# A fused attention, soft-MoE and MLP kernel: the first transfer of w1 goes behind row 19 instead of behind row 4

### Which function is being tuned?

```python
# 1. retention: q, k, v are (4, 8, 768, 64); per head a decayed running state
for t in range(S):
    state = gamma * state + einsum('bhd,bhe->bhde', k[:, :, t], v[:, :, t])
    y[:, :, t] = scale * einsum('bhd,bhde->bhe', q[:, :, t], state)
x = y.transpose(0, 2, 1, 3).reshape(3072, 512)
# 2. soft MoE: 8 experts, 4 slots each; w1 is (8, 512, 1024), w2 is (8, 1024, 512)
logits = x @ phi
slot_input = softmax(logits, over tokens).T @ x
slot_out[e] = relu(slot_input[e] @ w1[e]) @ w2[e]
x = softmax(logits, over slots) @ slot_out
# 3. MLP: w_in is (512, 2048), w_out is (2048, 512)
h = x @ w_in
out = (h * sigmoid(1.702 * h)) @ w_out
```

### What does the change do?

The list of rows behind which a transfer of w1 is issued is written out. Row 4 is no longer in it and row 19 is; as the fifteen transfers keep their order, the transfer that stood behind row 4 now stands behind row 5, and so on up to row 18's, which stands behind row 19. Behind rows 20, 21 and 22 stand the same transfers as before.

```diff
+W1_AFTER = [5, 6, 8, 9, 10, 12, 13, 14, 16, 17, 18, 19, 20, 21, 22]
...
             for g in range(RING, TILES):
                 load(g)
-                for i in range(((g - 4) * 15 + 19) // 20, ((g - 3) * 15 + 19) // 20):
-                    load_w1(i)
+                if g in W1_AFTER:
+                    load_w1(W1_AFTER.index(g))
```

### What does the profiler show before the change?

One profiled execution on the slowest core, in us unless ns is written; L12 is line 12 of the kernel. 1 busy time (PEld: TensorE's weight loads), 2 busy tenths in 40 slices (PEclk: granted clock), 3 DMA queues, 4 the chain that ended last, 5 costly groups with the idle time before them and its releaser, 6 DMA issues.

```text
span 444.7 us, 10606 instructions
## 1 busy us (share of the span) xinstructions
PE 433.4 (97%) x4378; PEld 377.5 (85%) x4378; DVE 248.9 (56%) x438; ACT 215.4 (48%) x428; POOL 249.4 (56%) x317
## 2 busy tenths in 40 slices
PE   8799999999999999999999999999999999999996
PEld 8688887878743356787899999999999999999996
DVE  1244736446472067899664747474746464646463
ACT  1133333333323046785566565656565656565651
POOL 2534435444110002998487676868686868686861
PEclk9699999999999999999999999999999999999999
DMA  8999999999999996000010101010101010101011
GB/s 296 373 342 384 407 401 414 415 358 415 336 396 422 420 413 282 1 24 25 1 49 1 49 0 50 1 49 0 49 1 49 0 49 1 49 1 47 2 49 48
DMA packets 15920, 74.14 MB, mean 167 GB/s; under 512 B 2048, under 2 KB 2176, under 8 KB 9856
## 3 DMA queue, kind: packets, MB, share of 16 engines
q1 hardware_dynamic: 15584, 72.95, 41.4%
q10 hardware_dynamic: 288, 0.51, 0.4%
HBM read 67.16 MB, written 6.29 MB: 165 GB/s over the span
## 4 chain that ended last, share of the span: by engine, by line
PE 85%; DMA 6%; DVE 6%; SPq 1%; ACT 1%; issue 0%; DVEq 0%
PE bank L926 45%; DMA ring<-in_qkv_dram 6%; PE bank L522 5%; PE bank L830 5%; PE bank L550 5%; PE bank L734 3%; PE bank L778 3%; PE bank L852 3%; PE bank L911 3%; PE bank L575 2%; PE bank L536 2%; DVE glo L1394 2%; PE bank L565 2%; DVE wtlo L1389 2%; PE bank L584 1%; PE bank L687 1%
## 5 line engine op out<-in xcount | busy, mean ns | idle before, releaser
L1101 ACT ACTIVATE z<-bank 128x512 f32<-128x512 f32 x95 | 56.8, 598 | 97.0 <-PE bank L830 97.0
L988 ACT ACTIVATE ghi<-z 128x512 fp32r<-128x512 f32 (+2 forms) x177 | 93.5, 573 | 3.2 <-POOL z L491 2.5
L926 PE MATMUL bank<-wthi,glo 128*128 128x256 f32 x320 | 90.6, 283 | 0.0
L926 PE MATMUL bank<-wtlo,ghi 128*128 128x256 f32 x320 | 90.6, 283 | 0.0
L926 PE MATMUL bank<-wthi,ghi 128*128 128x256 f32 x320 | 90.6, 283 | 0.0
L1407 DVE TENSOR_TENSOR glo<-z,ghi 128x384 fp32r<-128x384 f32 x80 | 47.6, 595 | 76.8 <-POOL z L491 76.8
L488 POOL TENSOR_TENSOR z<-z 128x256 f32<-128x256 f32 x80 | 85.8, 1072 | 6.3
L926 PE MATMUL bank<-whi,ghi 128*128 128x256 f32 x240 | 67.9, 283 | 0.0
L926 PE MATMUL bank<-wlo,ghi 128*128 128x256 f32 x240 | 67.9, 283 | 0.0
L926 PE MATMUL bank<-whi,glo 128*128 128x256 f32 x240 | 67.9, 283 | 0.0
L486 POOL TENSOR_TENSOR z<-z 128x128 f32<-128x128 f32 x80 | 41.6, 520 | 46.6 <-ACT z L1101 45.7
(11 more groups left out here) (168 smaller groups left out, 692.9 us busy)
## 6 DMA issues: line engine op xcount, KB each, us to landing
ring<-in_qkv_dram SPq DMA_DIRECT2D x18, 1024.0 KB, 7.8
w1a<-in_w_dram SPq DMA_DIRECT2D x15, 1024.0 KB, 9.9
w<-in_w_dram SPq DMA_DIRECT2D x10, 1024.0 KB, 10.7
w<-in_w_dram SPq DMA_DIRECT2D x12, 512.0 KB, 8.0
out_dram<-ot SPq DMA_DIRECT2D x23, 256.0 KB, 2.0
ring<-in_qkv_dram SPq DMA_DIRECT2D x8, 512.0 KB, 6.9
win<-in_w_in_dram SPq DMA_DIRECT2D x4, 1024.0 KB, 14.5
wraw<-in_w_out_dram SPq DMA_DIRECT2D x8, 512.0 KB, 15.8
```

The costliest lines, as they stand in the source:

```text
L926: last = pe.matmul(to, left, right, start=(opens and f == 0 and i == 0), stop=(f == HP - 1 and i == 2), skip_group_check=True)
L988: return nc.scalar.activation(dst, src, ACT.Copy)
L1101: nc.scalar.activation(z[n % 4][:, 0:4, :].rearrange("p a t -> p (a t)"), bank[:, 0, :], ACT.Gelu_apprx_sigmoid).then_inc(gated, 1)
```

### What were the times without the change?

| what | before |
|---|---|
| median of three runs | 443.38 us |
| the profiled execution: time, span | 446.5 us, 444.7 us |
| TensorE busy, share of the span | 433.4 us, 97% |
| VectorE, ScalarE, GpSimd busy | 248.9, 215.4, 249.4 us |
| chain of waits: TensorE, transfers of rows | 85%, 6% |
| transfers of rows (1024 KB), issue to landing, median | 7.8 us |
| transfers of w1 (1024 KB), issue to landing, median | 9.9 us |

### What was predicted before the run?

DMA engines full and TensorE nearly full while the rows run, so only TensorE's waits for rows can change; 0 to 0.8 us gained and 0 to 1.2 us of new waiting gave 443.6 us, range 441.8 to 445.6.

### What happened to the run time?

About level: a run takes 0.34% more time than it did.

Over 22 runs of each, the median went from 443.16 us to 444.75 us, a ratio of 1.0034 (95% interval 1.0018 to 1.0050). The change made the kernel slower by a third of a per cent, about 1.5 us.

The account below looks back on a forecast made before the run.

Parts of the forecast that it names:

- taking the transfer away: Rows 5 to 19: a megabyte less behind row 4 helps the rows that follow, a gain of 0 to 0.8 us.
- the return: Rows 20 to 23: the megabyte behind row 19 lands them up to 1.9 us later, 0 to 1.2 us of new waiting.
- The queue was thus nearly drained when row 5 was issued.: DMA queue before row 5, issued at 21.16 us: engines 45% idle to 22 us; without the megabyte it drains 2.5 us earlier.
- lagging DMA engines carry a backlog from row 4 on: Faster case, about 442 us: waits at 74.31 and for early rows go, and row 20 still arrives in time.

### Why was the prediction right in its range, and where its reasons failed?

The forecast was no difference over 1%, at 443.6 us between 441.8 and 445.6. The time came out at 444.75 us against 443.16 us, inside that range and clearly slower by 0.34% (0.18 to 0.50%). The main cause of the slowdown is the megabyte that is missing early in the DMA queue, not its return in front of row 20: with the first transfer of w1 behind row 5 instead of row 4, and each next one a place later, the DMA engines moved 344 GB/s instead of 405 from 18 to 34 us, one megabyte less. Six runs in which a transfer was taken away early (five times the one behind row 4, once the one behind row 5), with 13.6 to 14.0 MB moved by 40 us in their profiles, lay 0.27 to 0.35% above the kernel before, wherever the megabyte came back: behind row 15, behind row 19, behind row 23 or not at all. Three that kept it, with 14.8 to 15.0 MB, lay within 0.1%: the kernel before again, one with an extra transfer in front of row 20 alone, and one with the first transfer behind row 3. A fourth, with the first transfer put behind row 5 as a second one, had 14.8 MB too and lay 0.19% above (0.04 to 0.35%), which the volume by 40 us does not explain.

That the number came out in range is partly luck. The forecast was a sum of two terms, and each was off: taking the transfer away was to gain 0 to 0.8 us, and where that alone was done the kernel took 445.29 us, 0.28% or about 1.2 us more; the return was to cost 0 to 1.2 us, and where that alone was done no cost could be measured.

- *Taking the megabyte away behind row 4 gains 0 to 0.8 us, as there is little waiting between row 5 and row 19.* Wrong in its sign, as said: 0.28% slower (0.01 to 0.54%).
- *"The queue was thus nearly drained when row 5 was issued."* This is the step that failed. It was read from a start that few executions have: there row 2 came late, TensorE ran at half clock from 16 to 22 us, and row 5 was issued at 21.16 us (its mean granted clock was 0.992; of 87 other executions of the kernel before, one had a mean as low). In an execution near the median, row 5 is issued at 17.57 us and the DMA engines run without a gap, 426 and 397 GB/s in the two windows from 18 to 22 us. In the changed kernel they moved 350 and 242 GB/s there. The forecast took the time of that transfer for time that was idle anyway; it was in use.
- *The megabyte comes back in front of rows 20 to 23 and costs 0 to 1.2 us there.* The size of the whole was not far off, the reason was. With the transfer behind row 4 kept and one more put in front of row 20, the kernel was as fast as before (ratio 0.9992, 0.9971 to 1.0013), though row 20 waited 1.00 us in its one profile. With the megabyte returned behind row 15, so that rows 16 to 23 had the old order, it was as slow as the change (1.0035, 1.0013 to 1.0056).
- *Faster, at about 442 us, if lagging DMA engines carry a backlog from row 4 on.* It did not come. At full clock the DMA engines still had work when row 5 was issued (426 GB/s from 18 to 20 us), but taking a megabyte of it away did not make the kernel faster.

Where the loss arises: while the rows of 128 tokens are worked through. TensorE's scores of a row are the first to need its transfer. In the ten profiles at full clock, the stretch from the scores of the last row to the end of the span takes 332.8 to 333.0 us, but for three in which TensorE waited for w2 as well (333.3 to 334.7 us). Two profiled executions near their medians, the kernel before (443.00 us) and the order without the transfer behind row 5 (444.25 us), differ by 1.23 us at the scores of the last row. In the ten, the time less the waits of TensorE for rows, for w2 and for two stalls of about 1 us in row 8 lies between 439.3 and 440.5 us, while the time itself goes from 442.97 to 447.39 us, so these waits make up most of what separates executions. They do not separate the orders: from row 4 on, TensorE waited for rows 0.8 to 4.0 us in the six with a megabyte less early and 1.2 to 2.6 us in the three within 0.1%. Which rows wait changes from execution to execution (9, 14, 15, 19, 20 or 21, for example), so one profile cannot show a difference of 1.5 us in the median, and that the 1.5 us is waiting for rows is argued from the one pair.

The clock is not the whole of it. Executions with a mean granted clock of 0.996 or less were more frequent in the six runs (13 of 80 executions) than in the kernel before and the two other orders that lay within 0.1% of it (7 of 121). But with these left out, the medians of the six are still 1.0 to 1.8 us above those of the kernel before, so the lower clock of some executions is a part of the loss at most.

What stays open is how the missing megabyte makes the kernel late. It is not made up at once: from 34 to 86 us the DMA engines are full in either case (409 GB/s in the kernel before, 406 without the transfer behind row 5). It is made up for the most part from 86 to 104 us, 416 against 376 GB/s, and there, in that execution, rows 20 and 21 waited. So the megabyte may be paid for where it is moved later; returned behind the last row, it still left the kernel 0.27% slower, and TensorE waited 0.5 us for w2 in that profile. Against this as the whole cause stands only the kernel in which the megabyte is never moved (1.0028, 1.0001 to 1.0054); its interval nearly reaches no difference, and its one profile shows no more waiting for rows from row 5 on than the kernel before (1.1 and 1.2 us), but a stall of 1.02 us in the middle of row 8. Not settled either is why some of the loss stayed when the first transfer was put behind row 5 as a second one; a dip to 289 GB/s from 20 to 22 us was still in that profile.

### What carries over to other kernels?

A prefetch that waits for nothing can fill a stream whose other transfers wait for buffers. Here its first megabyte cost nothing that could be measured, behind row 4 or behind row 3, and taking it away cost 0.3%, wherever it was put instead. So ask of a transfer first whether the engines would be idle without it, and only then what it stands in front of. And before a small effect is read from a trace, see where that execution lies among the timed runs and whether its clock and its start are those of the others: here the first two traces showed the slower kernel 3.6 us ahead.

### What did the runs show of the hardware that was not expected?

TensorE stopped in the middle of a row with no semaphore behind it that the profile shows. In two of the ten profiles at full clock (447.39 and 445.3 us) it stood for 0.99 and 1.02 us between two of the sixteen matmuls of row 8; of the first of these:

```profile
42.26 0.65 PE L553 MATMUL bank<-probs,ring 128*64 128x128 f32 x7
43.89 0.76 PE L553 MATMUL bank<-probs,ring 128*64 128x128 f32 x9 [0.99 <-issue]
```

The DMA queue for instructions began one packet between 41 and 42 us in that execution, ahead of the stall, which lasted from 42.9 to 43.9 us:

```profile
q8 instruction: 1, 0.02, 6.0%
```

In the profile of the kernel before again, the packet of this part of the run began between 38 and 39 us, and there was no stall:

```profile
q8 instruction: 1, 0.02, 5.9%
```

So the packet came some 3 us later, and it looks as if TensorE ran out of code; that the packet held TensorE's code is not shown. The Trainium skill, "Runtime: NRT & Kernel Launch", section "Instruction fetch mechanics", says that a sequencer fetches its next block of instructions by a DMA queue of its own while it runs, at a cost that is mostly hidden; the trace agrees in eight of ten profiles, which show no such stall, and in two it shows a microsecond that may be this cost. Both were orders with little early volume (the change, and the one with the megabyte left out), but two cases in ten decide nothing on that, and what made the packet late was not tried.

The clock at the start also varied between executions. In the first trace of the kernel before, TensorE was idle for 2.18 us ahead of row 2, and the granted clock fell to 0.50 from 16 to about 22 us. With the megabyte left out, one execution was idle for 2.09 us at the same place, and the granted clock stayed at 1.00 in every window from 14 to 22 us.
